# Attention, dense layer and eight routed experts on one core: another order of work at the first experts

### What does this kernel compute?

```python
def reference(q, k, v, w_in, w_out, w_skip, w_gate, w1, w2):
    # 4 batches, 8 heads, 576 positions, 64 per head; local mask for heads 0-3, strided for 4-7
    x = softmax(mask(q @ k.T / 8)) @ v            # -> 2304 tokens x 512
    h = x @ w_in                                  # 512 -> 2048
    x = (h * sigmoid(1.702 * h)) @ w_out          # -> 512
    computed = x @ w_skip > 0                     # other tokens are passed through
    e_idx = argmax(x @ w_gate)                    # one of 8 experts
    gate_w = softmax(x @ w_gate)[e_idx]
    for e in range(8):                            # w1: 512 -> 1024, w2: 1024 -> 512
        m = computed & (e_idx == e)
        out[m] = x[m] + gate_w[m] * (relu(x[m] @ w1[e]) @ w2[e])
    return out
```

### Which lines change?

Expert 1's raw weights are loaded, from the last dense tile on, to second_raw, which lies in the half of w_lo where the dense down weights were; they are split in place as the down weights are used up. Expert 0's rest takes the raw chunks alone, and expert 1's takes the high and low parts; expert 0's py_rest is copied to first_rest by ScalarE. Loads of expert 2 wait for expert 0's rest. The If in begin_rest is gone: the rest_up is inside the one If of its tile. Gathers of main and rest rows have semaphores of their own. Expert 0's main rows are written with the slots of the early list (first_main). The last waits in the branch without extra tiles move from GpSimd to SyncE.

```diff
+        second = ExitStack()
+        sb("first_weights", [P, ECH * CH], to=second)
+        second_raw = sb("second_raw", [P, ECH, CH], to=second)
+        second.close()
         w_lo = sb("w_lo", [P, NCH * CH], F32R)
...
-        NEXT_HI, NEXT_LO = 6, 2
+        LATE = range(ECH - 3, ECH)
+        def second_chunk(s):
+            return [s - GF - 1] if s > GF else []
+        SECOND_CH = FB - GF - 1
+        def splits_ahead(t):
+            return NCH + (0 if is_first(t) else t * ECH - ECH)
...
# SyncE
-                    sp.wait_ge(w_lo_done, NCH + t * ECH + ch + 1 - ERAW)
-                    if not isinstance(t, int) or t > 1:
-                        sp.wait_ge(rest_up_done if ch < EUPCH else rest_down_done, t)
+                    if is_first(t):
+                        sp.wait_ge(w_lo_done, NCH)
+                    else:
+                        sp.wait_ge(w_lo_done, splits_ahead(t) + ch + 1 - ECH)
+                        sp.wait_ge(rest_up_done if ch < EUPCH else rest_down_done, 1 if isinstance(t, int) and t == 2 else t)
...
+            def load_second(ch):
+                sp.wait_ge(down_done, (NT - 1) * FB + ch + 2)
+                sp.dma_start(second_raw[:, ch:ch + 2, :],
+                             we[1, ch:ch + 2, :, :].rearrange("a p s -> p a s")).then_inc(second_in[ch // 2], 16)
...
# GpSimd
             gather_rest(1, late_slots[:, 2:3])
             scatter_slots(NT - 1)
+            pool.wait_ge(first_main_done, 1)
+            scatter_main(0, 0, 0)
+            pool.wait_ge(gathered[0], 16)
+            pool.wait_ge(gathered_rest[0], 16)
             pool.wait_ge(slots_stored, 16 * NT * TJ)
+            load_slots(gather_slots[0], 2 * N, gather_slots_in[0])
             load_slots(scatter_slots_of[0], 0, scatter_slots_in[0])
+            load_slots(scatter_slots_of[1], N, scatter_slots_in[1])
...
+                if is_first(t):
+                    pool.wait_ge(gather_slots_in[0], SLOTS_IN)
+                    gather_main(0, gather_slots[0][:, 0, 0:1])
+                    rest_at(gather_at[0], gather_slots[0], gather_at_done)
+                    scatter_rest(0, 0, 0)
+                    pool.wait_ge(gather_at_done, 1)
+                    gather_rest(0, gather_at[0][:, :])
+                    return
...
# ScalarE
                     if last:
                         for ch in early_chunk(s):
                             expert_hi(0, 0, ch)
+                        for ch in second_chunk(s):
+                            second_hi(ch)
...
                 if is_first(t):
-                    next_hi(NEXT_HI)
                     relu_of_rest(t)
-                    next_hi(NEXT_HI + 1)
                     xe_split_hi(t + 1, 1 - p)
                     copy_hT_rest(t)
-                    next_hi(*range(NEXT_HI + 2, NEXT_HI + 5))
-                    copy_xe_rest(t + 1, 1 - p)
-                    next_hi(*range(NEXT_HI + 5, ECH))
-                    relu_of_rest(t + 1)
+                    second_hi(ECH - 2)
+                    act.wait_ge(rest_down_done, 1)
+                    nc.scalar.activation(first_rest[:, :], py_rest, ACT.Copy).then_inc(first_rest_done, 1)
+                    second_hi(ECH - 1)
                     return
...
+                relu(t, 0)
+                relu_of_rest(t)
                 copy_hT_rest(t)
-                next_hi(0, 1, 2)
-                relu(t, 0)
-                next_hi(3, 4)
+                relu(t, 1)
+                next_hi(0)
                 split_h_hi(t, 0)
...
# VectorE
                 if is_first(t):
-                    next_lo(*range(NEXT_LO, 9))
+                    second_lo(ECH - 3)
+                    main_rows()
                     xe_split_lo(t + 1, 1 - p)
-                    next_lo(9, 10, 11)
-                    main_rows()
-                    next_lo(12, 13)
-                    rest_rows()
-                    next_lo(14, 15)
+                    second_lo(ECH - 2)
+                    second_lo(ECH - 1)
                     return
...
+                second = isinstance(t, int) and t == 1
+                for ch in () if second else LATE:
+                    expert_lo(t, p, ch)
+                next_lo(0)
                 split_h_lo(t, 0)
-                next_lo(5, 6, 7, 8)
+                next_lo(1, 2)
+                if not second:
+                    rest_rows(t, s, p)
+                next_lo(3, 4)
                 split_h_lo(t, 1)
-                next_lo(9, 10)
+                if second:
+                    rest_rows(0, 0, 0)
+                next_lo(5, 6, 7)
+                if second:
+                    rest_rows(t, s, p)
                 if more:
                     xe_split_lo(t + 1, 1 - p)
-                next_lo(11, 12, 13)
+                next_lo(8, 9, 10, 11)
                 main_rows()
-                next_lo(14, 15)
+                next_lo(*range(12, LATE[0]))
...
# TensorE
             def over_tile(t, p):
+                rest_up(t, p)
+                e_up(t, p, 1, range(KD // 2))
                 transpose_h_rest(t)
-                e_up(t, p, 0)
+                e_up(t, p, 1, range(KD // 2, KD))
+                transpose_h(t, 0)
                 rest_down(t, p)
+
+            def main_tile(t, p):
+                rest_out_free(t)
+                idle(rest_out[:, QD:]).then_inc(rest_up_done, 1)
                 e_up(t, p, 1, range(KD // 2))
...
+                e_up(t, p, 1, range(KD // 2, KD))
+                transpose_h(t, 0)
                 pe.wait_ge(relu_rest_done, t + 1)
                 idle(rest_out).then_inc(rest_down_done, 1)
...
             def routed_tile(s, p, t, more=True):
                 if is_first(t):
-                    first_rest(p)
-                    begin_rest(t + 1, 1 - p)
+                    first_rest_part(p)
                     return
                 over = over_of(t)
+                e_up(t, p, 0, range(KD // 2))
+                next_rest(t, p, s)
+                e_up(t, p, 0, range(KD // 2, KD))
                 with pe.If(over > 0):
                     over_tile(t, p)
                 with pe.Else():
                     main_tile(t, p)
-                transpose_h(t, 0)
-                e_up(t, p, 1, range(KD // 2, KD))
                 e_down(t, p, s + p, 0, range(FPO // 2))
                 transpose_h(t, 1)
                 e_down(t, p, s + p, 0, range(FPO // 2, FPO))
-                if more:
-                    transpose_xe(t + 1, 1 - p, s + p)
                 e_down(t, p, s + p, 1, range(FPO // 2))
                 if more:
-                    begin_rest(t + 1, 1 - p)
+                    next_main(t + 1, 1 - p, s + p)
                 e_down(t, p, s + p, 1, range(FPO // 2, FPO))
```

More of the change, by code:

```diff
@@ L65 @@
 SLOTS_IN = 32
+FILL = 16
 ROWS = E * N
@@ L601, in _ @@
             store_x2(NT - 2)
-            for t in range(1, E):
-                load_expert(t, t, range(ECH))
+            for ch in range(0, ECH, 2):
+                load_second(ch)
+            for t in range(2, E):
+                load_expert(t, t)
             def load_more(o):
                 e = sp.value_load(meta[0:1, bass.ds(o, 1)], min_val=0, max_val=E - 1)
-                load_expert(e, o + E, range(ECH))
+                load_expert(e, o + E)
             sp.wait_ge(meta_done, 1)
@@ L615, in _ @@
                         load_more(o + 1)
+            with sp.Else():
+                for p in range(2):
+                    sp.wait_ge(rows_stored[p], E // 2 * 16 * EH)
+                    sp.wait_ge(gathered[p], E // 2 * 16)
+                    sp.wait_ge(gathered_rest[p], E // 2 * 16)
+                    sp.wait_ge(gather_slots_in[p], (E // 2 - 1) * SLOTS_IN)
+                    sp.wait_ge(scatter_slots_in[p], E // 2 * SLOTS_IN)
         @block.gpsimd
@@ L856, in _ @@
                 pool.wait_ge(rows_stored[0], ((total + 1) >> 1) * (16 * EH))
-                pool.wait_ge(gathered[0], (((total + 1) >> 1) + 1) * (16 * EH))
-                pool.wait_ge(gathered[1], ((total >> 1) + 1) * (16 * EH))
+                pool.wait_ge(gathered[0], (((total + 1) >> 1) + 1) * 16)
+                pool.wait_ge(gathered[1], ((total >> 1) + 1) * 16)
+                pool.wait_ge(gathered_rest[0], (((total + 1) >> 1) + 1) * 16)
+                pool.wait_ge(gathered_rest[1], ((total >> 1) + 1) * 16)
+                for ch in LATE:
+                    pool.wait_ge(w_raw_in[ch], total * 16)
                 pool.wait_ge(gather_slots_in[0], ((total + 1) >> 1) * SLOTS_IN)
@@ L1019, in _ @@
             split_h_hi(0, 1)
-            for ch in range(NEXT_HI):
-                expert_hi(1, 1, ch)
+            for ch in range(SECOND_CH, ECH - 2):
+                second_hi(ch)
             copy_xe_rest(0, 0)
@@ L1318, in _ @@
             expert_lo(0, 0, EARLY_CH + 3)
-            for ch in range(NEXT_LO):
-                expert_lo(1, 1, ch)
+            second_lo(SECOND_CH)
+            second_lo(SECOND_CH + 1)
             nc.vector.memset(rest_bank[:, :], 0.0)
@@ L1371, in main_rows @@
```

(59 more changed lines are left out.)

86 lines of the change are left out of this document (48 added, 38 removed).

### What does the profiler show before the change?

How to read it: one execution, slowest core, us unless ns; L and a number is a source line. 1 busy time by engine, 2 the same in 40 slices (tenths; PEclk the granted TensorE clock), 3 DMA queues, 4 the chain that set the end, 5 groups by cost and what they waited for, 6 DMA issues and landing times.

```text
span 683.6 us, 13912 instructions
## 1 busy us (share of the span) xinstructions
PE 649.9 (95%) x4887; PEld 541.3 (79%) x4888; DVE 365.4 (53%) x1329; ACT 349.1 (51%) x1009; POOL 163.3 (24%) x210
## 2 busy tenths in 40 slices
PE   8989999999999999999999999999999689997984
PEld 4568888888888888989989899899887467776662
DVE  2867774565455524334334343343567558887741
ACT  3878875665655533333333333334445357776640
POOL 3446521232223202001001010010031454456330
PEclk9999999999999999999999999999999889999997
DMA  6558734333421253200201102001243187887730
GB/s 211 163 166 254 247 113 160 107 88 102 167 78 41 81 180 115 93 1 2 93 1 31 61 0 91 2 0 63 78 111 123 33 277 259 269 279 244 264 114 14
DMA packets 45414, 81.62 MB, mean 119 GB/s; under 512 B 6848, under 2 KB 10944, under 8 KB 45344
## 3 DMA queue, kind: packets, MB, share of 16 engines
q1 hardware_dynamic: 41360, 75.01, 33.7%
q0 software_dynamic: 3440, 4.67, 2.6%
q10 hardware_dynamic: 544, 1.05, 0.4%
HBM read 64.54 MB, written 16.94 MB: 119 GB/s over the span
## 4 chain that ended last, share of the span: by engine, by line
PE 84%; issue 4%; DVE 4%; DMA 2%; POOL 2%; ACT 2%; SPq 0%; DVEq 0%; POOLq 0%
PE ph L1478 28%; PE px L1491 28%; PE pe_h L1576 6%; PE py L1596 5%; PE pscore L1428 3%; PE ptrans L1437 3%; PE pctx L1450 2%; PE rest_out L1618 2%; PE rest_out L1638 2%; PE px L1688 2%; DMA more_raw<-we 1%; POOL probs L718 1%; PE ph L1502 1%; DVE w_lo L1069 1%; PE phT L1585 1%
## 5 line engine op out<-in xcount | busy, mean ns | idle before, releaser
L1478 PE MATMUL ph<-x_hi,w_hi 128*128 128x256 f32 x576 | 166.0, 288 | 0.4 <-DVE x_lo L1130 0.4
L1478 PE MATMUL ph<-x_lo,w_hi 128*128 128x256 f32 x576 | 160.4, 278 | 0.0
L1478 PE MATMUL ph<-x_hi,w_lo 128*128 128x256 f32 x576 | 160.2, 278 | 0.0
L1227 DVE SCALAR_TENSOR_TENSOR gated<-gated,ph 128x256 f32<-128x256 f32 x144 | 60.6, 421 | 185.6 <-ACT gated L953 185.6
L1491 PE MATMUL px<-w_hi,g_hi 128*128 128x512 f32 x288 | 117.7, 409 | 0.0
L1478 PEld LDWEIGHTS ph<-x_hi,w_hi 128*128 128x128 f32 x576 | 108.2, 188 | 7.6 <-issue 3.3
L1491 PE MATMUL px<-w_hi,g_lo 128*128 128x512 f32 x288 | 113.6, 394 | 0.0
L1491 PE MATMUL px<-w_lo,g_hi 128*128 128x512 f32 x288 | 113.0, 392 | 0.0
L1478 PEld LDWEIGHTS ph<-x_lo,w_hi 128*128 128x128 f32 x576 | 108.7, 189 | 3.7
L1478 PEld LDWEIGHTS ph<-x_hi,w_lo 128*128 128x128 f32 x576 | 108.6, 188 | 0.0
L953 ACT ACTIVATE gated<-ph 128x256 f32<-128x256 f32 x144 | 54.9, 382 | 99.9 <-PE ph L1478 99.9
(11 more groups left out here) (232 smaller groups left out, 970.4 us busy)
## 6 DMA issues: line engine op xcount, KB each, us to landing
more_raw<-we SPq DMA_DIRECT2D x96, 256.0 KB, 6.3
w_raw<-wf SPq DMA_DIRECT2D x32, 256.0 KB, 4.2
w_raw<-we SPq DMA_DIRECT2D x32, 256.0 KB, 3.7
vs<-vw SPq DMA_DIRECT2D x16, 384.0 KB, 3.3
qs<-qT SPq DMA_DIRECT2D x16, 288.0 KB, 3.8
ks<-kT SPq DMA_DIRECT2D x16, 288.0 KB, 4.8
xT_dram<-x_stage SPq DMA_DIRECT2D x16, 288.0 KB, 3.1
x_lo<-xT_dram SPq DMA_DIRECT2D x8, 512.0 KB, 3.9
```

Of the source, the lines that this page charges most:

```text
L1227: nc.vector.scalar_tensor_tensor(gated[s % 2][:, :], gated[s % 2][:, :], 1.0, ph[s % 2][:, 0:TT], ALU.add, ALU.mult).then_inc(gated_done, 1)
L1478: last = nc.tensor.matmul(ph[f % 2][:, 0:TT], up_w(w, k, f), x[p][:, k, :], start=(at == 0 and n == 0), stop=(at == KD - 1 and n == 2))
```

### How long did it take before?

| what | value |
| --- | --- |
| time, median of 3 | 681.32 us |
| the profiled execution's own time | 685.23 us |
| its span | 683.6 us |
| TensorE matmul busy | 649.9 us (95%) |
| VectorE busy | 365.4 us (53%) |
| ScalarE busy | 349.1 us (51%) |
| GpSimd busy | 163.3 us (24%) |
| DMA | 81.62 MB, mean 119 GB/s |
| chain that ended last, TensorE's share | 84% |

### What did the forecast say?

TensorE was taken to bound the kernel nearly everywhere except at the handover from expert 0 to expert 1. The terms 10 - 3.5 - 1 + 0.5 = 6 us gained gave 675.3 us, range 669.5 to 680.5.

### Faster or slower?

The kernel now needs 1.1% more time.

| what | before | after |
| --- | --- | --- |
| time, median of 4 runs | 681.13 us | 687.74 us |
| ratio to before, 95% interval | | 1.0107 [1.0086, 1.0127] |
| the profiled execution's own time | 685.23 us | 688.44 us |
| its span | 683.6 us | 686.8 us |
| TensorE matmul busy | 649.9 us | 647.2 us |

The changed kernel is 6.6 us slower, though TensorE is busy for 2.7 us less. The profiled execution of the kernel before was 3 us above the highest of its four timed runs, so the two traces differ by only 3.2 us; where its excess lies no row tells. In them, e_up and e_down are an expert's two products, a rest has a rest_up and a rest_down, and a far branch is the jump over the body with a rest to the one without, taken for experts 1, 5 and 7, which have no rest.

What follows compares the result with a forecast made beforehand.

Steps and rivals of the forecast that it cites:

- the handover: Between expert 0 and expert 1: TensorE's waits go, rest matmuls halve, expert 1 starts near 539 us, about 10 us gained.
- the bare branch: At expert 1's one switch: the far branch, before hidden behind the rows_rest wait, now shows about 3.5 us.
- I take 1 us of new waiting behind the short tile 5: In later tiles: loads wait for a rest_up and rest_down some 4 us later in the tile, costing 1 us.
- so they keep up: At expert 2's loads: they start 10 us earlier, enough to match expert 1's earlier start.
- The other side: Every expert tile waits 1 to 1.5 us more, VectorE's splits being squeezed; about 683 us; chance of slower 0.10.
- up to 1 us: At the last waits: moving them off GpSimd may give this much; the sum counts 0.5 us.

### Why was the prediction wrong?

In what follows, tile t is expert t's tile, e_up and e_down are its two products, and a rest is what an expert has beyond 128 rows, with a rest_up and a rest_down of its own. A switch is the If on TensorE that chooses a body with or without the rest, and its far branch is the jump over the body with the rest, taken for experts 1, 5 and 7.

**The main cause.** The change is slower (687.74 against 681.13 us) because it moved rest_up, which releases the loads of the next expert's up weights, from the end of the tile before to a place behind the first half of e_up in the tile itself. That e_up needs its own tile's split weights, so load, split, e_up, rest_up and the next load became a closed loop: 19.03 and 19.53 us in tiles 2 and 3, where the kernel before took 17.28 and 17.30 for the same matmuls. With the old order of the tiles (two switches for each) and the new handover from expert 0 to expert 1, the kernel took 676.25 us; its tiles 2 and 3 were back at 17.29 and 17.69 us, and its tiles 2 to 7 took 103.05 us in sum against 116.57 in the change, of which 1.9 us are expert 2's rest_up, done there in tile 1. With one switch still, but rest_up ahead of e_up in the tile, tiles 2 and 3 took 17.56 and 17.59 us. With the up chunks' loads freed from the wait, by letting rest_up read the high part of the weights, the kernel took 677.15 us; with the down chunks' loads freed, 684.94; with both, 674.35. About half of what the freed up chunks won lies in tile 1 (17.31 instead of 23.13 us), where the stall at the branch went too; the loop is seen in tiles 3 and 4, 17.86 us each instead of 19.53 and 21.33.

**Right: the handover.** The prediction put expert 1's start near 539 us and the gain at about 10 us; it started at 539.67 instead of 549.32, a lead of 9.65 us. The three reasons given (no wait for expert 1's gathered rest, half the rest matmuls, no rows_rest on the path) are all in that number and were not tried one by one.

**Right in the stall, short in its cost: the bare branch.** The prediction took off 3.5 us for expert 1's branch, which used to be hidden behind a wait; it stalled 3.77 us. What the stall cost was more, since the granted clock fell to half behind it. With expert 2's loads held back and TensorE's code unchanged, the stall was 1.10 us, 2.67 less, and tile 1 was 5.51 us shorter. And the forecast priced this one branch alone: the kernel before had stalled 3.86 and 3.32 us at the far branches of experts 5 and 7, the changed kernel 0 at both. That gain of 7 us stands in no term of the sum, and was lost with the rest.

What the prediction treated as a fixed price is not one: the far branches of all these kernels stalled for 0 to 6.89 us. The records of DMA packets in the traces show what the stalls wait for.
**Wrong, the step that failed: "I take 1 us of new waiting behind the short tile 5".** The prediction saw that the loads would wait for a rest_up and a rest_down that stand some 4 us later in the tile, and sized it, without a working, as if the tiles had that much slack. Tiles 2 to 7 became 1.75, 2.23, 1.56, 0.60, 2.74 and 1.79 us longer, 10.67 us in sum; less the 1.9 us of rest_up that moved in and with the 7.2 us of branch stalls that went, the new waiting and lower clock there come to some 16 us, an estimate from these figures. It never closed the loop from one tile's load to the next, and gave the landing of the chunks no time: one chunk of the next expert landed 6.11 us after its release and one a tile later 6.97 us. Its sentence that expert 2's loads start 10 us earlier "so they keep up" held for expert 2 alone (12.65 us earlier); expert 3's went out 1.57 us later than before. The other side was named in one sentence, 1 to 1.5 us for each expert tile and 683 us. Its size was near, about 1.8 us for each tile, and from 540 us on TensorE did wait for 5.8 us in sum for h_lo and for 4.4 us ahead of e_up. But the cause that it gave, VectorE's splits squeezed to the tile's end, did not decide: with that order kept and the loads freed the kernel took 674.35 us. In hindsight 10% was too small a chance for a slower kernel.

**Missed: tile 1.** Beside the branch, tile 1 waited 2.00 us between its transposes and e_down. The row names no releaser; by the code e_down waits there for h_lo, and a tile without a rest has nothing between them any more. In all the tile took 23.13 instead of 18.80 us, although a rest_up of 1.9 us had left it, so it lost 6.3 us; of these the forecast held 3.5. Moving the transposes up took the waits of 2.00 us in tile 1, 2.00 in tile 5 and 1.37 in tile 7 away and left 686.63 us, as other waits for h_lo and w_lo had grown.

**Small: "up to 1 us" from moving the last waits off GpSimd.** From the last e_down to the end of the span it is 7.43 us instead of 9.58. That is 2.15 us; no run tells whether the moved waits are its cause.

**What the change was worth.** Its handover with the two-switch order in tiles 2 to 7, expert 2's loads behind tile 1's branch and the transposes of h moved up in tile 1 took 672.78 us, 1.1% less than the kernel before (interval of the ratio 0.9850 to 0.9929). That is 8 us, near what the handover had promised; the new order of the other tiles cost more than that.

### What carries over to other kernels?

When an instruction that releases a buffer is moved, don't ask how much later it is but whether it now stands behind something that needs the next load; if so, add up the loop (release, load in its burst, splits, the work up to the release) and compare it with the period. A chain shows only the arrival that came last, and moving the one chunk that it named made this kernel 2.6 us slower: free a whole class of loads (all up chunks) before reordering one. And don't give a far branch a fixed price, since it moved between 0 and 6.9 us: look for the packets of the instruction queue beside the stall, and at what TensorE could do, and what else filled DMA, while they were on their way.

### What did the runs show of the hardware?

The far branch was not a constant: 0 to 1.35 us with e_up ahead and DMA at a share of 0.03 to 0.48 in the 3 us before, 6.89 us right behind another branch with the DMA share at 1.08. The packets behind which such stalls ended can be counted in the view of the DMA queues, here from 534 to 548 us in the changed kernel (packets, MB, share of 16 engines):

```profile
q8 instruction: 2, 0.03, 1.1%
```

TensorE also pays for such a stall in its clock. In the changed kernel the granted clock was 1.00 through the idle stretch from 542.82 to 546.59 us and fell to 0.50, the lower of its two levels (1.2 GHz), in 548 to 550 us, when matmuls were busy without a gap; the 22 matmul rows from 546.59 to 552 us were busy for 5.41 us at a mean of 0.68. The same 22 rows behind the stall of 1.10 us (expert 2's loads held back) were busy for 4.09 us at 1.00, the upper level (2.4 GHz). In the kernel with rest_up first in the tile, whose stall was 6.70 us, the clock (the column behind the five engines) was 0.74 over 540 to 550 us, with matmuls busy for 3.18 of 10 us:

```profile
540.00:550.00 10.00, 3.18 (x9) 2.54 (x10) 0.69 (x1) 1.30 (x4) 3.08 (x6) 0.74 1.06 350
```

With one switch in tile 1 and two in the others, whose stall was 1.35 us, it was 1.00 in the same stretch:

```profile
540.00:550.00 10.00, 8.44 (x52) 6.56 (x44) 1.73 (x3) 4.08 (x9) 8.53 (x13) 1.00 0.49 100
```
